# A gated feed-forward layer behind linear attention: the gate's activation as one ScalarE function, or as a function and a product

## The diff under test

ScalarE's activation of ps_gate uses Silu in place of Sigmoid and signals gate_used; VectorE's product with ps_gate and the semaphore between the two are gone. The activation that ran once on one column at the start uses Silu as well.

```diff
@@ -187,7 +187,6 @@
-        sig_done = sem("sig_done")
@@ -704,7 +703,7 @@
                 if what == 0:
                     after(act, gate_full, n, FC, f + 1)
                     after(act, h_lo_done, n, FC, f - 1)
-                    nc.scalar.activation(act_h[:, f % 2, toks], ps_gate[:, toks], ACT.Sigmoid).then_inc(sig_done, 1)
+                    nc.scalar.activation(act_h[:, f % 2, toks], ps_gate[:, toks], ACT.Silu).then_inc(gate_used, 1)
@@ -828,7 +827,7 @@
-            nc.scalar.activation(warm[:, :], gcol[:, 0:1], ACT.Sigmoid)
+            nc.scalar.activation(warm[:, :], gcol[:, 0:1], ACT.Silu)
@@ -906,8 +905,6 @@
                 if what == 1:
-                    after(dve, sig_done, n, FC, f + 1)
-                    tt(hidden, hidden, ps_gate[:, toks], ALU.mult).then_inc(gate_used, 1)
                     after(dve, gate_used, n, FC, f + 1)
                     after(dve, val_full, n, FC, f + 1)
                     tt(hidden, hidden, ps_val[:, toks], ALU.mult).then_inc(val_used, 1)
```

## The program it belongs to

```python
def _moe_ref(x, w_gate, w_val, w_out, rms_g):
    rms = np.sqrt(np.mean(x * x, axis=-1, keepdims=True) + 1e-06)
    xn = x / rms * rms_g
    g = xn @ w_gate
    silu = g * (1.0 / (1.0 + np.exp(-g)))
    val = xn @ w_val
    return (silu * val @ w_out).astype(np.float32)

def _moe2_ref(x, w1, w2, w3, w_out):
    h = np.maximum(np.maximum(x @ w1, x @ w2), x @ w3)
    return (h @ w_out).astype(np.float32)
```

## Where the time went without the edit

| what | value |
|---|---|
| time, median of 3 runs | 1029.7 us (1028.86 to 1030.01) |
| profiled execution, its own time | 1029.47 us |
| its span | 1027.8 us |
| TensorE (PE) busy | 987.8 us, 96% |
| VectorE (DVE) busy | 609.9 us, 59% |
| ScalarE (ACT) busy | 273.3 us, 27% |
| GpSimd (POOL) busy | 390.7 us, 38% |
| chain of work that ended last | PE 86%, DVE 8%, issue 3%, ACT 1% |
| line 707, ScalarE, act_h from ps_gate | 84 instructions, 45.0 us, mean 535 ns |
| line 910, VectorE, act_h times ps_gate | 84 instructions, 50.7 us, mean 604 ns |
| line 913, VectorE, act_h times ps_val | 84 instructions, 51.4 us, mean 611 ns |

### One profiled run, no edit

The page is one execution under the profiler, slowest core; times in us unless marked ns, Lnnn a source line. Parts: engine busy times, 40 slices in busy tenths (PEclk is TensorE's granted clock), DMA queues, the critical chain, the costliest instruction groups (busy, mean ns, idle before and its releaser), DMA issues.

```text
span 1027.8 us, 16311 instructions
## 1 busy us (share of the span) xinstructions
PE 987.8 (96%) x5680; PEld 873.3 (85%) x5680; DVE 609.9 (59%) x999; ACT 273.3 (27%) x536; POOL 390.7 (38%) x396
## 2 busy tenths in 40 slices
PE   4688999999999999999999999999999999999998
PEld 3578999988888888888888888888888888898988
DVE  7878699878787877687787867344331212121221
ACT  2233322413133221413133222333321212121211
POOL 4524474544553545354644545122120201111111
PEclk9789999999999999999999999999999999999999
DMA  6523221304021221203030400212201010101000
GB/s 203 177 85 108 78 79 47 124 1 143 12 91 33 91 63 53 70 29 113 10 111 12 131 24 5 92 47 73 96 1 62 8 54 15 46 17 44 23 8 31
DMA packets 36208, 64.52 MB, mean 63 GB/s; under 512 B 4929, under 2 KB 22721, under 8 KB 36161
## 3 DMA queue, kind: packets, MB, share of 16 engines
q1 hardware_dynamic: 30288, 52.12, 16.0%
q10 hardware_dynamic: 5872, 11.80, 3.8%
HBM read 54.46 MB, written 9.44 MB: 62 GB/s over the span
## 4 chain that ended last, share of the span: by engine, by line
PE 86%; DVE 8%; issue 3%; ACT 1%; POOL 1%; DMA 1%; SPq 0%; DVEq 0%; POOLq 0%; ACTq 0%
PE ps_sc L507 10%; PE ps_acc L489 8%; PE ps_acc L491 8%; PE ps_acc L490 8%; PE ps_gate L489 6%; PE ps_val L489 6%; PE ps_val L491 6%; PE ps_gate L491 6%; PE ps_val L490 6%; PE ps_gate L490 6%; PE ps_desk L531 3%; PE ps_sc L491 2%; PE ps_sc L489 2%; PE ps_sc L490 2%; DVE A L964 2%
## 5 line engine op out<-in xcount | busy, mean ns | idle before, releaser
L1176 POOL TENSOR_TENSOR kT<-kT,wT 128x256 f32<-128x256 f32 x164 | 163.7, 998 | 168.5 <-PE ps_sc L507 119.0
L507 PEld LDWEIGHTS ps_sc<-rB,kT 128*128 128x128 f32 x1152 | 151.9, 197 | 31.5 <-DVE rB L941 20.1
L507 PE MATMUL ps_sc<-rB,kT 128*128 128x128 f32 x1152 | 158.4, 283 | 20.9 <-DVE rB L941 10.0
L1149 POOL TENSOR_TENSOR h_lo<-act_h,h_hi 128x512 fp32r<-128x512 f32 (+1 forms) x83 | 101.7, 1225 | 116.3 <-ACT h_hi L711 113.2
L941 DVE TENSOR_TENSOR rB<-rB,wT 128x512 f32<-128x512 f32 x144 | 119.3, 834 | 39.4 <-PE ps_sc L507 35.0
L1244 POOL TENSOR_TENSOR h_lo<-h2f,h_hi 128x512 fp32r<-128x512 f32 x36 | 46.2, 1283 | 247.6 <-ACT h_hi L879 247.6
L489 PE MATMUL ps_gate<-x_hi,wg_hi 128*128 128x512 f32 (+1 forms) x252 | 96.8, 384 | 9.1 <-DVE act_h L910 7.1
L711 ACT ACTIVATE h_hi<-act_h 128x512 fp32r<-128x512 f32 (+1 forms) x84 | 47.9, 571 | 199.0 <-DVE act_h L913 198.7
L964 DVE COPY_PREDICATED A<-mask,ps_sc 128x512 f32<-128x512 uint8 x120 | 99.9, 833 | 0.0
L489 PE MATMUL ps_acc<-h_hi,wo_hi 128*128 128x512 f32 (+1 forms) x252 | 95.8, 380 | 0.4 <-POOL h_lo L1149 0.2
L489 PE MATMUL ps_val<-x_hi,wv_hi 128*128 128x512 f32 (+1 forms) x252 | 95.8, 380 | 0.0
(11 more groups left out here) (135 smaller groups left out, 1967.4 us busy)
## 6 DMA issues: line engine op xcount, KB each, us to landing
kT<-in_k_channels SPq DMA_DIRECT2D x24, 256.0 KB, 3.5
wT<-in_w_channels SPq DMA_DIRECT2D x24, 256.0 KB, 4.1
rB<-in_r_channels SPq DMA_DIRECT2D x48, 128.0 KB, 2.6
kL<-in_k_tokens SPq DMA_DIRECT2D x24, 192.0 KB, 2.4
rL<-in_r_tokens SPq DMA_DIRECT2D x24, 192.0 KB, 2.5
vL<-in_v_tokens SPq DMA_DIRECT2D x24, 192.0 KB, 2.4
x_scratch<-x1s SPq DMA_DIRECT2D x6, 768.0 KB, 4.3
xn<-x_scratch SPq DMA_DIRECT2D x6, 768.0 KB, 4.3
```

The source lines that it names most:

```text
L507: last = mm(ps_sc[:, j, q * T:(q + 1) * T], kT[2 * duo + j][:, q, :], rights, start=True, stop=True)
L1149: tt(h_lo[:, f % 2, toks], act_h[:, f % 2, toks], h_hi[:, f % 2, toks].bitcast(F32), ALU.subtract).then_inc(h_lo_done, 1)
L1176: tt(half(kT[b][:, :, :], h, 0), half(kT[b][:, :, :], h, 0), block_decay(b, h, 1), ALU.mult).then_inc(k_scaled, 1)
```

## Measured

Change in run time: -0.34%.

With the change the kernel takes 1026.2 us, the median of eight runs, before it 1029.3 us (8 runs). One of the eight runs with the change was disturbed and took 3493 us; the other seven lie between 1025.45 and 1027.09 us, with a median of 1025.7 us, and the comparison uses those alone. The ratio is 0.9966, with a 95% interval of 0.9957 to 0.9976: 3.5 us faster (1029.3 times 0.0034), where 5.6 us were forecast.

What follows compares the result with a forecast made beforehand. TensorE was taken to bound the kernel where the change acts; 7.1 us won, less about 2.5 given back, plus about 1 for score copies, made 5.6 us: 1024.1 us, 8 times in 10 between 1019 and 1028.5.

Steps and rivals of the forecast that it cites:

- free time from the third tile on: From the third tile on, TensorE has no idle time; removing the product's 50.7 us of VectorE time there gives nothing.
- 7.1 us of waits: Half-width tiles, before 200 us: TensorE's 7 waits for the gate product, 7.1 us in all, go as ScalarE frees ps_gate.
- 2.5 given back: Half-width tiles: about 2.5 us of the win returns as waits for the value product or the rescaling on busy VectorE.
- 1 won on the waits for the score copies: Half-width tiles: of 5.0 us of TensorE waits for VectorE's score copies, about 1 us is won.
- Both VectorE terms: Half-width tiles: about 2.5 us given back at the value product or rescaling, and about 1 us won on score copies.
- The feared table loads: Around each batch's squares: 1.28 us loads if Silu's table lacks Square; kernel about 1034 us; chance of slower 0.08.

## Review

### Why the prediction was mostly right, and its sum too large

**What bounds the kernel.** The prediction said that TensorE bounds it, and that VectorE's product with the gate is free time from the third tile on, so that removing it there gives nothing. That holds as far as the timing can tell: between 200 and 640 us TensorE waits for 0.9 us in all, and not for the product. With the change in all passes but the first, 72 of the 84 products gone, the kernel took 1028.7 us, at a ratio of 0.9998 (0.9988 to 1.0007) to before. VectorE's busy time fell from 609.9 to 560.5 us with the full change, 49 us, and 3.5 us of time came of it.

**Where the gain comes from.** The prediction placed it in the tiles of half width, at 7.1 us of waits in which TensorE stood for the gate's PSUM bank. That these waits go is the main cause of the measured gain, and all of them lie in the first of the two passes of half width: in the first pass of the gated layer, which runs beside the second duo (pair of batches) of tile 0 and the splitting of the weights, VectorE is late (26.3 of 32 us busy between 54 and 86 us). With the change those 7.1 us are gone, and the pass takes 66.2 us in place of 69.3. With the change in that pass alone, 12 products of 84, the kernel was 2.5 us faster than before (ratio 0.9976, 0.9967 to 0.9986), and the pass took 66.1 us.

**The step that was mis-sized.** The sum was 7.1 us won, 2.5 given back, 1 won on the waits for the score copies (VectorE's copies of the attention scores out of PSUM). The 7.1 us are right, and the value product took back 2.1 us, near the 2.5. The last term has the wrong sign: the waits for the score copies did not shrink, they grew, between 54 and 120 us from 0.6 to 2.4 us. It was also too large for what stood there: the 5.0 us of such waits that it drew on lie for the most part before 54 us, in the first duo, where no product runs, and only 0.6 us between 54 and 120 us and 0.8 between 120 and 200. TensorE, no longer held at the gate bank, reaches the score matmuls sooner and finds VectorE's copy not done: at the longest of these waits it arrived 3.2 us earlier than before and the copy started 2.2 us earlier. With 0.2 us more for h_lo the net is 3.0 us in the first pass (7.9 us of waits to 4.9). Between the end of that pass and the start of the last one the kernel gains another 0.5 us (531.9 to 531.4), of which no run shows the cause. Both VectorE terms are one thing: with the wait at the gate bank gone, part of it comes back at later instructions of the same late engine.

**What each half of the change is worth.** The change frees the bank earlier and frees VectorE. The prediction named both and weighed neither; it gave the credit to the release. With the early release and a dummy instruction of the product's size left on VectorE, the kernel took 1029.5 us (1.0004, 0.9992 to 1.0015): no gate wait, but 4.0 us at the value bank and 2.5 us at the score copies. So the release alone does not bring the gain. With the product gone and the release left on VectorE, behind a copy of one column, it took 1028.9 us (0.9994, 0.9985 to 1.0003), with 5.6 us of gate waits. By single traces, either half alone saves about 1 us of waits in the first pass, both together 3.0. That both are needed for the gain of 3.5 us rests on the times; that together they save more than 1 and 1 us is less sure, as two traces with the same instructions (one with addresses moved by 4 bytes) differ by 0.8 us of waits, and as each copy still took 147 ns on VectorE where the product took 413. Why both should be needed was not tried.

**The feared table loads.** The prediction gave the risk that Silu and Square would sit in different tables as the strongest way to slower. It did not come: the trace has one table load of 1.28 us, and the activation that reads the gate takes 535 ns in the mean with Silu as with Sigmoid. The Trainium skill, "ScalarE: Activation LUTs", under "Step-by-step: what each stage is for", states that an element costs the same whatever the function and that only the cost of switching table sets differs; the trace agrees, with 535 ns on both sides and no switch.

### What to carry to other kernels

Price a freed instruction by the waits of the bounding engine, stage by stage: here 72 of 84 removed products, where TensorE hardly ever idled, changed nothing measurable, and 12 brought 2.5 us. When a wait on a late engine goes, count part of it as moving to the instructions behind it in that engine's queue, and do not book the neighbouring waits as a gain: here 3.9 of 7.1 us came back on that engine. Put a helper tensor of an experiment where it moves no other address, or the experiment also measures the move.

### What the runs showed of the hardware

- **Four bytes in SBUF.** One unused column of 4 bytes per partition, allocated ahead of the weights, took the changed kernel from 0.9966 to 1.0055 times the time before (1026.2 and 1035.0 us; two runs of the latter). Matmuls of 128x512 in the maxout layer went from 389 to 395 or 396 ns, those of 128x384 stayed at 335 ns, and weight loads at 188 ns; that layer went from 298.6 to 304.8 us. In the 128x512 ones the weights moved and the activations (x_hi, x_lo) did not; in the 128x384 ones both did. The gated layer has 128x512 matmuls of both kinds: between 660 and 720 us those of gate and value, with x_hi and x_lo in place, went from 389 to 395 or 396 ns, and those of the output, where both operands moved, from 389 to between 389 and 393 ns. So the width alone does not decide it. What does is open: no other shift was tried.
- **Early part of the run.** The first duo's time to the first mark differs between traces of kernels that run the same instructions up to there but for Silu in the place of Sigmoid on one column (48.4 to 51.2 us), as does the mean granted clock between 30 and 54 us (0.62 to 0.71). Differences below about 2 us are better read between marks than from the whole of single traces.
